# GpSimd subtracts the row maxima before one exponential per group, and the splits ahead of the first quad in another order

## Chip, core and metric

The kernel runs on one core of a Trainium2 chip. The metric is the device time of one execution in microseconds; the number given for the kernel before is the median of three runs. The engines are TensorE (PE, matmuls and transposes), VectorE (DVE), ScalarE (ACT) and GpSimd (POOL); SyncE (SP) issues the DMAs. Each engine works through its own list of instructions in order and waits on semaphores where it needs another engine's result.

## What is computed

Three layers in float32: local attention with summary tokens, a token and channel mixer, and a second channel mixer with shifted tokens.

```python
# attention: B=2, H=8, S=768, D=64, block=32, window=16
k_sum = k.reshape(B, H, nb, block, D).max(axis=3)
v_sum = v.reshape(B, H, nb, block, D).mean(axis=3)
scores_l = scale * np.matmul(q, k.transpose(0, 1, 3, 2))
...
scores_l_m = np.where(mask_l, scores_l, -1000000000.0)       # |i - j| < window
scores_all = np.concatenate([scores_l_m, scores_s], axis=-1)
scores_all = scores_all - np.max(scores_all, axis=-1, keepdims=True)
a = np.exp(scores_all)
a = a / (np.sum(a, axis=-1, keepdims=True) + 1e-09)
...
# mixer 1
h = np.maximum(xt @ w_tok1, 0.0) @ w_tok2
u = x + h.transpose(0, 2, 1)
h2 = np.maximum(u @ w_ch1, 0.0) @ w_ch2
x = u + h2
# mixer 2
k = np.maximum(xk @ w_k, 0.0)
v = k * k @ w_v
r = 1.0 / (1.0 + np.exp(-(xr @ w_r)))
out = r * v
```

## The kernel before

Every engine's list is written out by hand, and that order and the semaphores are all that sets the order of work. Large products are made of three matmuls: each operand is split into a high part (ScalarE or GpSimd, a copy to a rounded float32) and a low part (operand less high part, on VectorE or GpSimd); L1212 to L1214 multiply high by high, and the two mixed ones.

**Attention** goes by pairs of heads, p = 0 to 7, and each pair has three groups r = 0, 1, 2 of four blocks of 64 queries. G = 3p + r numbers the groups. A block's scores have 120 columns: 96 local keys and 24 summary keys. What the text calls a round is `pair(p, ...)` on each engine. Rounds 0 to 5 also prepare pair p+2 (turning q and k by transposes, cutting the key windows, summing the values); rounds 6 and 7 don't, and TensorE fills them with tiles of the token mixer.

In a round TensorE does, for each r: four transposes of the exponentials of group G (L1242), the scores of group G+3 (L1194), then at r=0 the transposes of k of pair p+2 (L1161, waiting for the load of kn), at r=1 those of q, at r=2 the matmul `sum_vs(p + 2)` (L1184), which needs GpSimd's summed values `v1`; then the products of group G with the values (L1264). VectorE does `maxima(G + 3)` (L854: mask added, negated scores into `s_sb[r]`, the negated row maximum into `nmx`), the row sums (L864) of group G, parts of the preparation, and the normalising. ScalarE copies the transposed exponentials out (L649), takes the exponentials of group G+2 (L616, one instruction per block, with `nmx` as its bias), and copies q, k and the summed values out (L596, L604, L609). GpSimd does in each round `sum_values(p + 2)` (three additions, L515, L517, L520, the first waiting for the load of v8), the low part of a piece of the token weights (L530), and `split_x(p)`, the low part of the attention output (L536). SP's list has in each round the spread of the summed values (L387), the loads of kn and qn (L367), v8 (L381), vw (L376) and a piece of the token weights (L417).

**Between attention and the channel mixer** TensorE computes the token tiles 0 to 7 (`token`, L1282 and L1212 to L1214), the hidden tiles of the second batch (`h1H`/`h1L` number 2 and 3), and then quad 0. A quad is seven products of quarter matrices (a Strassen-like scheme, `PRODUCTS` names the operands), in the order P1, P6, P2, P7, P5, P4, P3. Quad 0 has the token tiles 8 to 15 between its products; tile 8, behind the first product, needs both h1L of the second batch (`h1l_done`). The operands ucH and ucL (numbers 0 to 6) are split on ScalarE (`high_u`, L692) and VectorE (`low_u`, L970) from sums that VectorE makes (`combine_u`, L986). GpSimd's `split_w2(q)` (L566, L570) splits the w2 weights for quad q.

Of the kernel before, what the change touches and what calls it, by code (L numbers as in the profile page):

```python
# [7 lines left out]
F32 = mybir.dt.float32  # L8
F32R = mybir.dt.float32r
ALU = mybir.AluOpType  # L10
ACT = mybir.ActivationFunctionType
# [7 lines left out]
def build_program(nc, q, k, v, w_tok1, w_tok2, w_ch1, w_ch2, mu_k, mu_r, w_k, w_v, w_r, out):  # L19
    B, NH, S, D = q.shape  # L20
    P = 128
    DM = NH * D
    TOK = w_tok1.shape[1]
# [8 lines left out]
    COLS = LOC + NSUM  # L32
    NU = S // UQ
    GU = 4
# [20 lines left out]
    with ctx:  # L55
        def sem(name):
            return ctx.enter_context(nc.semaphore(name))
# [163 lines left out]
        ks_ready, kw_ready = sem("ks_ready"), sem("kw_ready")  # L221
        scores_done, max_begun = sem("scores_done"), sem("max_begun")
        max_done = sem("max_done")
        exp_done, t_done, aT_done = sem("exp_done"), sem("t_done"), sem("aT_done")
        av_done, norm_done = sem("av_done"), sem("norm_done")
        eps_done, rinv_done = sem("eps_done"), sem("rinv_done")
# [43 lines left out]
        def halves(ap):  # L270
            return ap.rearrange("p (a n) -> p a n", a=2)
# [198 lines left out]
        def _(pool):  # L470
# [48 lines left out]
                pool.wait_ge(vs_summed, p + 1)  # L519
                pool.tensor_tensor(v1[:, :, :], v2[:, :, 0, :], v2[:, :, 1, :], ALU.add).then_inc(v1_ready, 1)  # L520

            def pair(p, par, i=None):
                if i is not None:
                    sum_values(p + 2)
                    pool.wait_ge(wh_done, p + 1)
                    if par == 0:
                        hi, lo = wt1H[:, bass.ds(2 * i, 2), :], wt1L[:, bass.ds(2 * i, 2), :]
                    else:
                        hi, lo = wt2H[:, :, bass.ds(TOK * i, TOK)], wt2L[:, :, bass.ds(TOK * i, TOK)]
                    pool.tensor_tensor(lo, halves(stg[par][:, 0:512]), hi.bitcast(F32),  # L530
                                       ALU.subtract).then_inc(wl_done, 1)
                split_x(p)

            def split_x(p):
                pool.wait_ge(xh_done, 3 * p + 3)
# [1 line left out]
                                   ALU.subtract).then_inc(xl_done, 1)  # L537

            sum_values(0)
            sum_values(1)  # L540
            with pool.Fori(0, NP // 2 - 1) as i:
                for par in range(2):
                    pair(2 * i + par, par, i)
            pair(NP - 2, 0)
            split_x(NP - 1)

            def sums_w1(n):
# [28 lines left out]
            for q in range(NQ):  # L576
                if 1 <= q < NQ - 1:
                    sums_w1(q + 1)
                if q < 2:
                    pool.wait_ge(tok2_done, 2 * KT * (q + 1))  # L580
                wait_second(pool, q - 2)
                split_w2(q)

# [2 lines left out]
        def _(act):  # L586
# [23 lines left out]
                               ACT.Copy).then_inc(qbank_read, 1)  # L610

            def exps(G, r, par):
                act.wait_ge(max_done, GU * G + GU)
                for n in range(GU):

                    act.activation(e_sb[par][:, n, :], s_sb[r][:, n, :], ACT.Exp, bias=nmx[:, r, n:n + 1],  # L616
                                   scale=-1.0).then_inc(exp_done, 1)


            act.sem_inc(norm_done, 2)  # L620
# [92 lines left out]
            act.wait_ge(u_done, 2 * KT)  # L713
            high_u(0, 3)
            high_u(0, 4)
            high_u(0, 5)
            high_h1(2)
            high_u(0, 6)
            high_u(0, 2)
            high_h1(3)  # L720

            def mixed(g, which, dst, steps=range(KT + 1)):

# [89 lines left out]
        def _(dve):  # L813
# [103 lines left out]
            for part in range(2):  # L917

                loop = dve.Fori(0, NP // 2 - 1) if part == 0 else None
                i = loop.__enter__() if loop else NP // 2 - 1  # L920
                for par in range(2):
                    p = 2 * i + par
                    for r in range(NG):
                        G, gp = 3 * p + r, (3 * par + r) % 2
                        if part == 0 or par == 0:
                            maxima(G + 3, r, 1 - gp, GU * G + GU)
                        if part == 1 and 3 * par + r == 2 * NG - 1:
                            low_h1(0)
                            low_h1(1)


                        row_sums(G, r, gp)
                        if part == 0 and r == 0:
                            turn_out_k(p + 2, 0, 2 * p + 4)
                        elif part == 0 and r == 1:
                            summary_keys(p + 2)
                        elif part == 0:
                            high_wt(par, i)
                        invert(G, r)
                        if part == 0 and r == 0:  # L940
                            turn_out_k(p + 2, 1, 2 * p + 4)
                        elif part == 0 and r == 1:
                            cut_windows(par, 3 * p + 3)
                        normalise(G, p, r, gp)
                        if part == 0 and r == 1:
                            add_summaries(p + 2, par)
                        if r == NG - 1:
                            high_x(G, p)
                if loop:
                    loop.__exit__(None, None, None)  # L950
# [62 lines left out]
            for i in (4, 5, 6):  # L1013
                combine_u(0, i)
            low_u(0, 3)
            low_u(0, 4)
            low_u(0, 5)
            low_h1(2)
            low_u(0, 6)
            low_u(0, 2)  # L1020
            low_h1(3)

            def mixed(g, which, hi, lo, steps=range(KT + 1)):

# [133 lines left out]
        def _(pe):  # L1158
# [78 lines left out]
            def pair(p, par, prep):  # L1237
                for r in range(NG):
                    G, gp = 3 * p + r, (3 * par + r) % 2
                    pe.wait_ge(exp_done, GU * G + GU)  # L1240
                    for n in range(GU):
                        ins = pe.transpose(bT[gp][0:COLS, n * P:n * P + P], e_sb[gp][:, n, :], ident[:, :])  # L1242
                    ins.then_inc(t_done, 1)
# [195 lines left out]
```

## Time and profile before

| | us |
|---|---|
| median of 3 runs (lowest, highest) | 496.17 (495.71, 496.63) |
| the profiled execution, its own time | 496.88 |
| its span in the trace | 494.8 |
| TensorE busy / VectorE / ScalarE / GpSimd | 470.8 / 294.4 / 225.3 / 140.3 |
| 79.30 to 98.50 (rounds 6 and 7): TensorE busy of 19.20 | 18.51 |
| 143.90 to the end: TensorE busy of 350.90 | 346.35 |
| start: TensorE's six transposes of k at 14.54 | 1.51 |
| first round: VectorE's maxima of r=1 end | 26.3 |
| 112 to 118: VectorE's three operations of 768 columns beside GpSimd's w2 split (L970, L986, L986) | 1.33, 1.47, 2.05 |
| the same with GpSimd idle, duration / from one start to the next | 0.95 / 0.87 |

The page counts an engine as busy while an instruction of it runs. TensorE is busy for 95% of the span, so time can come from the stretches in which it waits, or runs at the lower clock: a matmul of 128x384 starts every 0.17 us at full clock and every 0.32 at half of it. The rows of the trace are read by what stands in brackets behind an instruction: the idle time of its engine ahead of it, and what ended it.

### The profile page before, as it was taken

The page shows a single profiled execution, that of the slowest core. Times are in us where ns is not written, and L with a number is a line of the kernel's source. Part 1 is how long each engine was busy: PE and PEld are TensorE (multiplying, and loading weights), DVE is VectorE, ACT ScalarE, POOL GpSimd, SP SyncE. Part 2 cuts the span into 40 slices and gives each one's busy share as a digit, 9 for nine tenths or more (in the row PEclk, how much of TensorE's full clock was granted, in tenths as well). Part 3 has the DMA queues.
Part 4 walks back from the last instruction along what each step waited for, and adds up shares of the span by engine and source line. Part 5 has one row for each costly group of instructions (what it writes and reads, how often), then busy time and mean ns, then how long its engine had stood idle before and what let it go on. Part 6 is the DMA issues. An engine that isn't in the chain of part 4 may idle for free.

```text
span 494.8 us, 8248 instructions
## 1 busy us (share of the span) xinstructions
PE 470.8 (95%) x2896; PEld 423.8 (86%) x2896; DVE 294.4 (59%) x672; ACT 225.3 (46%) x475; POOL 140.3 (28%) x147
## 2 busy tenths in 40 slices
PE   4888889997999999999999999999999999999996
PEld 4777778786999999999998998999889889989985
DVE  5588877479476656655646776576726246454521
ACT  3799887554233334232222342436535335344411
POOL 6354554164053356533526346000000000000000
PEclk9999999999899999999999999999999999999999
DMA  9999995302012121221203223230010010001001
GB/s 203 184 200 213 243 214 125 112 9 77 1 43 86 45 85 57 71 86 42 86 1 127 85 87 129 87 126 0 1 64 0 0 43 21 0 0 64 0 0 64
DMA packets 53465, 38.11 MB, mean 77 GB/s; under 512 B 21440, under 2 KB 45760, under 8 KB 53440
## 3 DMA queue, kind: packets, MB, share of 16 engines
q1 hardware_dynamic: 53440, 37.78, 30.1%
q8 instruction: 15, 0.25, 0.2%
q14 instruction: 10, 0.08, 0.1%
HBM read 33.43 MB, written 3.15 MB: 74 GB/s over the span
## 4 chain that ended last, share of the span: by engine, by line
PE 75%; SPq 6%; DVE 5%; issue 4%; DMA 4%; ACT 2%; POOL 2%; ACTq 0%; POOLq 0%; DVEq 0%
PE bank L1212 18%; PE bank L1214 18%; PE bank L1213 18%; PE bank L1345 12%; PE bank L1346 6%; DMA kn<-in_k_dram 3%; SPq L367 2%; SPq L376 2%; DVE w1L L962 1%; DVE ucL L970 1%; DMA v<-in_v_dram 1%; PE bank L1264 1%; DVE rL L1063 1%; SPq L387 1%; PE bank L1194 1%
## 5 line engine op out<-in xcount | busy, mean ns | idle before, releaser
L1212 PE MATMUL bank<-ucH,w1H 128*128 128x384 f32 x168 | 57.1, 340 | 0.6 <-DVE c L1058 0.4
L1214 PE MATMUL bank<-ucH,w1L 128*128 128x384 f32 x168 | 56.7, 337 | 0.0
L1213 PE MATMUL bank<-ucL,w1H 128*128 128x384 f32 x168 | 56.6, 337 | 0.0
L740 ACT ACTIVATE rH<-c 128x384 fp32r<-128x384 f32 x36 | 18.9, 526 | 69.3 <-DVE c L1058 69.3
L1214 PE MATMUL bank<-xkH,WkL 128*128 128x384 f32 x128 | 43.1, 336 | 0.0
L1212 PE MATMUL bank<-xkH,WkH 128*128 128x384 f32 x128 | 43.0, 336 | 0.0
L1213 PE MATMUL bank<-xkL,WkH 128*128 128x384 f32 x128 | 42.9, 335 | 0.0
L570 POOL TENSOR_TENSOR w2L<-stg,w2H 128x512 fp32r<-128x512 f32 x24 | 38.9, 1640 | 1.0
L1214 PE MATMUL bank<-WvH,k2L 128*128 128x512 f32 x96 | 37.8, 394 | 0.0
L1213 PE MATMUL bank<-WvL,k2H 128*128 128x512 f32 x96 | 37.8, 394 | 0.0
L1134 DVE SCALAR_TENSOR_TENSOR k<-bank,kr 128x384 f32<-128x384 f32 x32 | 17.8, 555 | 33.4 <-ACT kr L790 33.4
L1345 PE MATMUL bank<-rL,w2H 128*128 128x512 f32 x96 | 37.6, 392 | 0.0
L1345 PE MATMUL bank<-rH,w2H 128*128 128x512 f32 x96 | 37.6, 392 | 0.0
L1345 PE MATMUL bank<-rH,w2L 128*128 128x512 f32 x96 | 37.6, 392 | 0.0
L1212 PE MATMUL bank<-WvH,k2H 128*128 128x512 f32 x96 | 37.3, 389 | 0.0
L1212 PEld LDWEIGHTS bank<-ucH,w1H 128*128 128x128 f32 x168 | 31.8, 189 | 4.6 <-issue 1.4
L790 ACT ACTIVATE kr<-bank 128x384 f32<-128x384 f32 x32 | 15.6, 487 | 44.0 <-PE bank L1214 44.0
L555 POOL TENSOR_TENSOR w1S<-stg 128x256 f32<-128x256 f32 x12 | 10.5, 877 | 79.4 <-PE bank L1214 79.4
L1063 DVE SCALAR_TENSOR_TENSOR rL<-c,rH 128x384 fp32r<-128x384 f32 x36 | 24.6, 682 | 14.2 <-ACT rH L740 14.2
L1213 PEld LDWEIGHTS bank<-ucL,w1H 128*128 128x128 f32 x168 | 32.1, 191 | 0.0
L1214 PEld LDWEIGHTS bank<-ucH,w1L 128*128 128x128 f32 x168 | 31.7, 189 | 0.0
L616 ACT ACTIVATE e_sb<-s_sb,nmx 128x120 f32<-128x120 f32 x96 | 29.8, 382 | 3.3 <-DVE nmx L854 3.3
(141 smaller groups left out, 1202.3 us busy)
## 6 DMA issues: line engine op xcount, KB each, us to landing
stg<-in_moe_w_ch_dram SPq DMA_DIRECT2D x24, 512.0 KB, 3.4
vw<-in_v_dram SPq DMA_DIRECT2D x16, 240.0 KB, 4.6
kn<-in_k_dram SPq DMA_DIRECT2D x16, 192.0 KB, 3.8
qn<-in_q_dram SPq DMA_DIRECT2D x16, 192.0 KB, 4.1
v<-in_v_dram SPq DMA_DIRECT2D x16, 192.0 KB, 4.6
out_dram<-o_sb SPq DMA_DIRECT2D x12, 256.0 KB, 2.0
stg<-in_moe_w_k_dram SPq DMA_DIRECT2D x4, 512.0 KB, 3.5
stg<-in_moe_w_v_dram SPq DMA_DIRECT2D x4, 512.0 KB, 4.2
```

Source lines behind the costliest of these rows:

```text
L555: pool.tensor_tensor(s1, a21, a22, ALU.add).then_inc(w1s_done, 1)
L570: pool.tensor_tensor(lo[:, part], stg[slot][:, part], hi[:, part].bitcast(F32), ALU.subtract).then_inc(wb_split, 1)
L616: act.activation(e_sb[par][:, n, :], s_sb[r][:, n, :], ACT.Exp, bias=nmx[:, r, n:n + 1], scale=-1.0).then_inc(exp_done, 1)
L740: act.activation(rH[slot][:, f, half * GR:half * GR + GR], src, ACT.Relu).then_inc(rh_done, 1)
L790: act.activation(kr[f % 2][:, :], bank[f % 2][:, 0:GR], ACT.Relu).then_inc(kr_done, 1)
L1063: dve.scalar_tensor_tensor(out=rL[slot][:, f, half * GR:half * GR + GR], in0=src, scalar=0.0, in1=hi.bitcast(F32), op0=ALU.max, op1=ALU.su ...
L1134: dve.scalar_tensor_tensor(out=k2[f % 2][:, :], in0=bank[f % 2][:, 0:GR], scalar=0.0, in1=kr[f % 2][:, :], op0=ALU.max, op1=ALU.mult).then ...
L1212: pe.matmul(dst, wH, mH, start=start, stop=False, **more)
L1213: pe.matmul(dst, wH, mL, start=False, stop=False, **more)
L1214: return pe.matmul(dst, wL, mH, start=False, stop=stop, **more)
L1345: pe.matmul(wide, w, r[slot][:, f, 0:512], start=begin, stop=end, skip_group_check=True)
L1346: ins = pe.matmul(side, w, r[slot][:, f, 512:S], start=begin and d % 2 == 0, stop=end, skip_group_check=True)
```

## The change

In attention GpSimd gets a subtraction for each group (`below_max`): it waits for the group's four maxima, subtracts the broadcast `nmx` from all 480 columns of `s_sb[r]` in place, and ScalarE then takes one exponential of 480 columns without a bias, where it took four of 120. GpSimd's loop is written out, and the order in a round is new: subtraction r=0, the split of x of the round before, subtraction r=1, the sum of the values, subtraction r=2, the low part of the token weights. The semaphore `exp_done` counts groups instead of blocks.

Ahead of the first quad, ScalarE and VectorE take h1H and h1L number 2 and 3 earlier in their lists, and GpSimd's split of w2 for quad 0 waits for the second product of that quad (`prod_done`, P6) instead of for token tile 7.

```diff
+            def below_max(G, r):
+
+                pool.wait_ge(max_done, GU * G + GU)
+                pool.tensor_tensor(s_sb[r][:, :, :], s_sb[r][:, :, :],
+                                   nmx[:, r, :].unsqueeze(2).to_broadcast([P, GU, COLS]),
+                                   ALU.subtract).then_inc(sub_done, 1)
...
-            def pair(p, par, i=None):
+            def pair(p, par, i=None, earlier=True):
+                for r in range(NG):
+                    below_max(3 * p + r + 3, r)
+                    if r == 0 and earlier:
+                        split_x(p - 1)
+                    if i is not None and r == 1:
+                        sum_values(p + 2)
                 if i is not None:
-                    sum_values(p + 2)
...
+                    low_wt(p, par, i)
...
             sum_values(0)
+            below_max(0, 0)
+            below_max(1, 1)
             sum_values(1)
-            with pool.Fori(0, NP // 2 - 1) as i:
-                for par in range(2):
-                    pair(2 * i + par, par, i)
+            below_max(2, 2)
+            for p in range(NP - 2):
+                pair(p, p % 2, p // 2, p > 0)
             pair(NP - 2, 0)
+            split_x(NP - 2)
             split_x(NP - 1)
...
-                if q < 2:
-                    pool.wait_ge(tok2_done, 2 * KT * (q + 1))
+                if q == 0:
+                    pool.wait_ge(prod_done, P6)
+                elif q == 1:
+                    pool.wait_ge(tok2_done, NGR * KT)
...
             def exps(G, r, par):
-                act.wait_ge(max_done, GU * G + GU)
-                for n in range(GU):
-
-                    act.activation(e_sb[par][:, n, :], s_sb[r][:, n, :], ACT.Exp, bias=nmx[:, r, n:n + 1],
-                                   scale=-1.0).then_inc(exp_done, 1)
+                act.wait_ge(sub_done, G + 1)
+                act.activation(e_sb[par][:, :, :], s_sb[r][:, :, :], ACT.Exp, scale=-1.0).then_inc(exp_done, 1)
...
             high_u(0, 4)
+            high_h1(2)
             high_u(0, 5)
-            high_h1(2)
             high_u(0, 6)
+            high_h1(3)
             high_u(0, 2)
-            high_h1(3)
```

On GpSimd, one round of the loop before (round 0, the even one; v8, v4, v2 and v1 are the steps of the sum of values):

```order
L515 TENSOR_TENSOR v4_80<-v8_79 96x512
L516 ISA
L517 TENSOR_TENSOR v2_81<-v4_80 96x256
L518 REGISTER_ALU
L519 REGISTER_ALU
L520 TENSOR_TENSOR v1_82<-v2_81 96x128
L525 REGISTER_ALU
L530 ISA
L530 TENSOR_TENSOR wt1L_52<-stg0_55,wt1H_51 128x512
L535 ISA
L536 ISA x2
L536 TENSOR_TENSOR xL_50<-u_114,xH_49 128x768
```

On GpSimd, one round after the change (round 1):

```order
L526 TENSOR_TENSOR s_sb0_89<-s_sb0_89,nmx_63 128x480
L551 TENSOR_TENSOR xL_50<-u_114,xH_49 128x768
L526 TENSOR_TENSOR s_sb1_90<-s_sb1_90,nmx_63 128x480
L516 TENSOR_TENSOR v4_80<-v8_79 96x512
L518 TENSOR_TENSOR v2_81<-v4_80 96x256
L521 TENSOR_TENSOR v1_82<-v2_81 96x128
L526 TENSOR_TENSOR s_sb2_91<-s_sb2_91,nmx_63 128x480
L536 TENSOR_TENSOR wt2L_54<-stg1_56,wt2H_53 128x2x256
```

Three subtractions are new, and the sum of the values, which opened the round, stands behind the subtraction of r=1 and the split of x.

On VectorE, ahead of the first quad (ucT the sums, ucL the low parts of the operands, h1L1 the low parts of the second batch's hidden tiles), before:

```order
L986 TENSOR_TENSOR ucT0_99<-u_114,ucT0_99 128x768
L970 TENSOR_TENSOR ucL0_100<-ucT0_99,ucH0_98 128x768 x3
L913 SCALAR_TENSOR_TENSOR h1L1_120<-bank6,h1H1_119 128x512
L970 TENSOR_TENSOR ucL0_100<-ucT0_99,ucH0_98 128x768
L970 TENSOR_TENSOR ucL0_100<-u_114,ucH0_98 128x768
L913 SCALAR_TENSOR_TENSOR h1L1_120<-bank7,h1H1_119 128x512
```

and at the same place of VectorE's list after the change:

```order
L1003 TENSOR_TENSOR ucT0_99<-u_114,ucT0_99 128x768
L987 TENSOR_TENSOR ucL0_100<-ucT0_99,ucH0_98 128x768
L930 SCALAR_TENSOR_TENSOR h1L1_120<-bank6,h1H1_119 128x512
L987 TENSOR_TENSOR ucL0_100<-ucT0_99,ucH0_98 128x768 x2
L930 SCALAR_TENSOR_TENSOR h1L1_120<-bank7,h1H1_119 128x512
L987 TENSOR_TENSOR ucL0_100<-ucT0_99,ucH0_98 128x768
L987 TENSOR_TENSOR ucL0_100<-u_114,ucH0_98 128x768
```

The last h1L now has two operand splits behind it instead of ahead of it, and the first one two more. ScalarE's list is changed in the same way.

## Rows read from the trace of the kernel before

**Rows 1.** Stages: stretch, length; busy PE, PEld, DVE, ACT, POOL; PEclk, DMA share, GB/s.

```profile
19.90:79.30 59.40, 52.17 (x574) 44.50 (x573) 47.21 (x229) 52.52 (x141) 29.35 (x28) 0.97 1.12 208
...
120.70:127.90 7.20, 4.18 (x16) 3.91 (x15) 4.00 (x6) 1.11 (x3) 0.00 (x0) 0.76 0.00 0
```

**Rows 2.** Timeline, TensorE in attention: start, duration, instruction, [idle before, what ended it].

```profile
28.07 0.40 PE L1184 MATMUL bank<-v,sel 96*24 96x128 f32 x2
...
47.69 0.40 PE L1184 MATMUL bank<-v,sel 96*24 96x128 f32 x2
...
51.35 0.87 PE L1161 MATMUL bank<-ident,kn 128*128 128x128 f32 x6 [0.97 <-DMA kn<-in_k_dram]
52.15 0.74 PE L1264 MATMUL bank<-vw,aT 120*64 120x65 f32 x16
52.82 0.66 PE L1242 MATMUL bank<-ident,e_sb 128*120 128x128 f32 x4
...
55.22 0.73 PE L1264 MATMUL bank<-vw,aT 120*64 120x65 f32 x16
...
57.35 0.40 PE L1184 MATMUL bank<-v,sel 96*24 96x128 f32 x2
...
78.83 0.40 PE L1184 MATMUL bank<-v,sel 96*24 96x128 f32 x2
```

**Rows 3.** Timeline, VectorE: the last instruction of the maxima of r=0 and r=1.

```profile
52.23 0.07 DVE L854 DVE_READ_ACCUMULATOR2_ANT nmx<- 128x1 f32 x1
...
55.54 0.08 DVE L854 DVE_READ_ACCUMULATOR2_ANT nmx<- 128x1 f32 x1
```

**Rows 4.** Timeline, GpSimd: end of the first sum of values, and a round.

```profile
12.97 0.45 POOL L520 TENSOR_TENSOR v<-v 96x128 f32<-96x128 f32 x1
...
51.97 1.82 POOL L536 TENSOR_TENSOR xL<-u,xH  x1 [0.62 <-DVE xH L884]
54.46 1.28 POOL L515 TENSOR_TENSOR v<-v 96x512 f32<-96x512 f32 x1 [0.67 <-DMA v<-in_v_dram]
...
56.71 0.45 POOL L520 TENSOR_TENSOR v<-v 96x128 f32<-96x128 f32 x1 [0.16 <-POOL v L517]
```

**Rows 5.** Timeline, ScalarE at the start: exponentials, then the summed values.

```profile
12.64 1.25 ACT L616 ACTIVATE e_sb<-s_sb,nmx 128x120 f32<-128x120 f32 x4 [3.31 <-DVE nmx L854]
14.13 0.27 ACT L609 ACTIVATE vsb<-bank 24x128 f32<-24x128 f32 x1 [0.24 <-PE bank L1184]
```

**Rows 6.** Timeline, TensorE in the sixth round, around the longest wait.

```profile
71.51 0.87 PE L1161 MATMUL bank<-ident,kn 128*128 128x128 f32 x6 [1.71 <-DMA kn<-in_k_dram]
...
72.99 1.11 PE L1242 MATMUL bank<-ident,e_sb 128*120 128x128 f32 x4
...
76.70 0.73 PE L1264 MATMUL bank<-vw,aT 120*64 120x65 f32 x16
```

**Rows 7.** Timeline, TensorE around the first products of quad 0.

```profile
120.68 0.49 PE L1282 MATMUL bank<-ident,u 128*128 128x128 f32 x3
124.19 0.69 PE L1212 MATMUL bank<-wt2H,h1H 128*128 128x384 f32 x1 [3.02 <-DVE h1L L913]
...
127.90 0.49 PE L1282 MATMUL bank<-ident,u 128*128 128x128 f32 x3
...
130.33 0.49 PE L1282 MATMUL bank<-ident,u 128*128 128x128 f32 x3
```

**Rows 8.** Timeline, ScalarE, GpSimd and VectorE ahead of quad 0.

```profile
120.47 0.59 ACT L640 ACTIVATE h1H<-bank 128x512 fp32r<-128x512 f32 x1
...
113.05 3.86 POOL L570 TENSOR_TENSOR w2L<-stg,w2H 128x512 fp32r<-128x512 f32 x2
...
110.24 0.96 DVE L986 TENSOR_TENSOR ucT<-u 128x768 f32<-128x768 f32 x1
...
115.68 2.05 DVE L986 TENSOR_TENSOR ucT<-u 128x768 f32<-128x768 f32 x1
...
123.46 0.68 DVE L913 SCALAR_TENSOR_TENSOR h1L<-bank,h1H 128x512 fp32r<-128x512 f32 x1
```

More of the change, by code:

```diff
@@ L223, in build_program @@
         max_done = sem("max_done")
+        sub_done = sem("sub_done")
         exp_done, t_done, aT_done = sem("exp_done"), sem("t_done"), sem("aT_done")
@@ L520, in sum_values, with low_wt @@
                 pool.tensor_tensor(v1[:, :, :], v2[:, :, 0, :], v2[:, :, 1, :], ALU.add).then_inc(v1_ready, 1)
-            def pair(p, par, i=None):
-                if i is not None:
-                    sum_values(p + 2)
[L525 to L532, printed above, removed]
+            def below_max(G, r):
[3 more added lines that the diff above has]
+                                   ALU.subtract).then_inc(sub_done, 1)
+            def low_wt(p, par, i):
+                pool.wait_ge(wh_done, p + 1)
+                if par == 0:
+                    hi, lo = wt1H[:, bass.ds(2 * i, 2), :], wt1L[:, bass.ds(2 * i, 2), :]
+                else:
+                    hi, lo = wt2H[:, :, bass.ds(TOK * i, TOK)], wt2L[:, :, bass.ds(TOK * i, TOK)]
+                pool.tensor_tensor(lo, halves(stg[par][:, 0:512]), hi.bitcast(F32),
+                                   ALU.subtract).then_inc(wl_done, 1)
+            def pair(p, par, i=None, earlier=True):
[5 more added lines that the diff above has]
+                        sum_values(p + 2)
+                if i is not None:
+                    low_wt(p, par, i)
             def split_x(p):
@@ L925, in _ @@
                         if part == 0 or par == 0:
-                            maxima(G + 3, r, 1 - gp, GU * G + GU)
+                            maxima(G + 3, r, 1 - gp, G + 1)
                         if part == 1 and 3 * par + r == 2 * NG - 1:
@@ L1015, in _ @@
             low_u(0, 3)
+            low_h1(2)
             low_u(0, 4)
             low_u(0, 5)
-            low_h1(2)
+            low_h1(3)
             low_u(0, 6)
             low_u(0, 2)
-            low_h1(3)
             def mixed(g, which, hi, lo, steps=range(KT + 1)):
@@ L1239, in pair @@
                     G, gp = 3 * p + r, (3 * par + r) % 2
-                    pe.wait_ge(exp_done, GU * G + GU)
+                    pe.wait_ge(exp_done, G + 1)
                     for n in range(GU):
```

## Prediction

> **What bounds the kernel now.** I read four views in this order. First the busy time by stage [rows 1]: in the stretch from 19.90 to 79.30 us, the looped part of attention, TensorE (52.17 of 59.40), ScalarE (52.52) and the DMA engines (share 1.12) are all close to full, while GpSimd is busy for 29.35. So no engine there has much room, and a gain on ScalarE alone is a gain only if nothing else sets the round. From 120.70 to 127.90 us TensorE is busy for 4.18 of 7.20 at a mean granted clock of 0.76. That is the one open gap behind attention; in the last 350.90 us of the span TensorE was busy for 346.35 (table of the profile).
>
> Second, TensorE's timeline [rows 2], to see what paces a round, that is one pair of heads (three groups). The sum of the values (L1184) is issued once a round: at 28.07 in the first and at 78.83 in the sixth, so a round takes (78.83 - 28.07)/5 = 10.15 us. What ends TensorE's longest wait in a round is the load of kn: 0.97 us at 51.35 [rows 2], 1.71 at 71.51 [rows 6]. TensorE's waits for ScalarE are 0.23 us at most in the loop.
>
> Third, VectorE and GpSimd in the same round [rows 3, 4], because the edit puts GpSimd between them and ScalarE. Fourth, the stretch before the first quad [rows 7, 8]: TensorE waits 3.02 us, until 124.19, for h1L, and starts again at half pace.
>
> **The change, part by part.** (a) *One exponential for four.* Four of 120 columns take 1.25 us [rows 5]. One of 480 columns takes at most what 128x512 takes, 0.59 [rows 8]. That saves 0.65 us for each of 24 groups, 15.6 us of ScalarE's time. Its worth is another matter: TensorE waits for kn, not for ScalarE, so inside the loop I book nothing for it; what would be late next is the load. After the loop, from 79.3 us, TensorE was back to back (18.51 us busy of 19.20, table), so nothing there either.
>
> (b) *24 subtractions on GpSimd.* The trace of before has none. Nearest above is 96x512 with two inputs in 1.27 us (L515); 96x128 takes 0.45 [rows 4]. That is 0.18 us plus 2.13 ns a column, so 1.20 us for 480 columns. Bounds: 0.45, the shortest two-input row, below; 1.93 above, which is half of the 3.86 us that two w2L subtractions of 512 columns took beside a busy VectorE (L570) [rows 8]. I take 1.20, the loop's own rows being of that kind. GpSimd's round grows from 2.5 (values) + 1.27 (512 columns of a token weight) + 1.82 (split of x, L536) = 5.6 us to 5.6 + 3.6 = 9.2.
>
> (c) *What stands behind a subtraction.* GpSimd works in order, and the sum of values for the next-but-one pair now stands behind the subtraction of group r=1, which waits for VectorE's maxima of that group. TensorE's L1184 waits for those values, and behind L1184 stand the products with the values of r=2 and the whole next round. In the round of before the maxima of r=1 end at 55.62 and L1184 starts at 57.35, that is 1.73 us later [rows 2, 3]. After the change it needs 0.1 (semaphore) + 1.20 (subtraction) + 2.70 (three additions, 54.46 to 57.16 [rows 4]) + 0.1 = 4.1 us. TensorE is therefore held for about 2.4 us in each of the six rounds that sum values, and the wait for kn (0.97) then disappears into it.
>
> (d) *The new round.* Call T the end of a sum of values. Two chains lead to the next one. By data: L1184 at T+0.1; to the products of r=0, 52.15 - 47.69 - 0.97 = 3.49 [rows 2]; from their start to the end of the maxima of r=1, 55.62 - 52.15 = 3.47 [rows 2, 3]; then 0.1 + 1.20 + 2.75. Sum 11.1; VectorE is in that order still at the maxima of r=0 when it should take up the row sums, which adds 0.4: 11.5. By GpSimd's own order: the maxima of r=0 end at 52.31, that is 4.62 after L1184, so at T+4.7 [rows 2, 3]; subtraction r=0 to T+6.0; the split of x 1.82 (1.55 in other rounds), to T+7.8; subtraction r=1 to T+9.1; the values to T+11.85. The later one counts: 11.85 us, against 10.15.
>
> (e) *Clock.* A hold of 2.4 us is longer than any in the loop of before, where the wait of 1.71 us at 71.51 was followed by half pace: the same stretch, from the transposes of one group to the next products with values, took 76.70 - 72.99 = 3.71 us there and 55.22 - 52.82 = 2.40 at full clock [rows 2, 6]. After the wait of 0.97 there was none. If each hold is followed by such a fall, 1.31 us come on top of the data chain: 11.5 + 1.3 = 12.8 us a round. The Trainium skill ("TensorE: Matmul & The Clock Gate", section "What's actually happening") says that the gate passes 1.2 GHz after idling and 2.4 GHz after being busy; by that rule the fall belongs to the forecast, and without it the sum is that of the first rival.
>
> (f) *Start.* ScalarE takes the first exponentials before it copies the first summed values out, and SP's first spread and its loads of the next pairs wait for that copy. Before, the copy began at 14.13. Now the values end at 13.42, the subtraction at 14.7, the exponential at 15.3 [rows 4, 5]: 1.2 us later, for TensorE, VectorE and SP alike. Then the first round: its maxima of r=1 (26.3 before, table) end at 27.5, the subtraction at 28.8, the values at T1 = 31.5. L1184 goes from 28.07 to 31.6, 3.5 us later, the 1.2 included.
>
> (g) *To the end of attention.* The sixth sum of values ends at 31.5 + 5 x 12.8 = 95.5, L1184 at 95.6 against 78.83: +16.8; one more fall of the clock follows, +1.3: +18.1. From there to the first quad TensorE's work is the same as before, and the split of x before the token stage stays where it was, waiting for VectorE.
>
> (h) *The splits before the first quad.* TensorE waits for the last h1L, which before stood last on both engines. Its h1H began at 120.47 only because ScalarE had another split in front of it; TensorE had finished the tile before the six matmuls of the first product, which take 1.05 us and end at 120.68: at some 119.7 [rows 7, 8]. Now h1H can run from 119.8 to 120.4. VectorE's h1L stood at 123.46 behind two splits of 0.87 more than now, and its chain had been stretched by GpSimd's w2 split, which is moved behind the quad's second product: 2.05 instead of 0.96 for the same number of columns [rows 8], and with the two others of that stretch (table) 2.0 us in all. 123.46 - 1.73 - 2.0 = 119.7, so h1H sets it: h1L from 120.45 to 121.1, where TensorE is ready at 120.93, a quarter of a microsecond after it starts the transposes of 120.68. The wait all but goes, and with it the half pace: the stretch 120.68 to 127.90 took 7.22 us and the same one a product later 2.43 [rows 7], so -4.8, less 0.2 left of the wait: -4.6. Next late are the two splits put behind (ready at 121.9 and 122.8; their products come after 128). The w2 split now runs from 123.4 to some 128; it is read from 144 on, and until 129 VectorE has only operations with a PSUM operand there, which in the trace keep 0.56 us beside it.
>
> Beside a row: VectorE's ucT took 2.05 us while GpSimd's w2 split ran, and 0.96 without [rows 8]. The Trainium skill ("GPSIMD Engine Reference", section "1. Specifications") says why this may happen: the two engines share their SBUF interfaces, and instructions of VectorE with two SBUF inputs or in a two-port mode collide with GpSimd's. That speaks for (h) and against (b): if it struck the subtractions too, at 1.93 each, the round by GpSimd's order would be 13.3 instead of 11.85.
>
> **Sum.** Profiled execution 496.88 + 18.1 - 4.6 = 510.4; it stood 0.7 above the median of the runs, so 509.7.
>
> **The rivals.** *The clock holds.* Everything as above, but the half pace does not come: T6 = 31.5 + 5 x 11.85 = 90.75, L1184 at 90.85, +12.0; 496.2 + 12.0 - 4.6 = 503.6. For it: VectorE's chain, not TensorE's, sets 11.85, and part of a fall would hide in it. Against: [rows 6]. *The clock stays low.* In the first 20 us TensorE was busy about two thirds of the time and its six transposes of 128x128 at 14.54 took 1.51 us (table) instead of 0.87. If the loop fell into that state, a round of some 8.6 us of TensorE work would near 14 us: 31.5 + 5 x 14 = 101.5, +22.8 +1.3, 515.7. *GpSimd is quick* (0.6 us a subtraction): data chain 10.9, order chain 10.65, first round 1.2 us earlier; 30.3 + 5 x 10.9 = 84.8, +6.1, 497.7. *The other side, faster:* the held L1184 is absorbed, since loads of kn pace the round anyway and no hold is added; then only the start's 1.2 stays, 496.2 + 1.2 - 4.6 = 492.8. This decides at a round of 10.15 + (4.6 - 3.5)/5 = 10.4 us, so it needs a subtraction and a sum of values that together take 2.6 us where the rows say 3.9; the additions alone take 2.7, more than the 1.73 there is. *The quad's gain fails* (another operand is late in place of h1L): 514.3 with the forecast's rounds.
>
> **How the numbers follow.** Forecast (rounds of about 12.8, 507 to 513) 0.50; clock holds (501 to 507) 0.22; clock stays low 0.06; gain in the quad missing 0.05; quick GpSimd, between 497.2 and 501, 0.09; within 0.2% (495.2 to 497.2, about what a measurement can tell from no change) 0.02; faster 0.06. The range 500 to 514.5 leaves out the low cases, the clock that stays low and some of the missing gain. Slower 0.92, same 0.02, faster 0.06.
>
> **What would show it.** Right: waits of TensorE at L1201 (the new line of L1184) for GpSimd's last addition, 2 us or more in each of six rounds; subtractions near 1.2 us; L1201 at about 31.6 in the first round and 12 to 13 us from one to the next; granted clock under 1 behind each hold; no wait for kn; ScalarE's busy time down by some 15 us with no gain; the wait at 124.19 gone from before the first quad. Wrong: rounds of 10 us with a kn wait left; subtractions under 0.7 us; a granted clock of 1 with rounds near 11.9; or a wait before token tile 8 for another operand.

## The result: 9.7 us slower, in two groups of times

| | median us (lowest, highest) | ratio to before (95% interval) |
|---|---|---|
| before | 495.94 (494.04, 496.63) | |
| after | 505.59 (501.91, 510.57) | 1.0174 (1.0132 to 1.0216) |

The ratio leaves out the execution of 510.57 us, which is over 1.5% slower than the fastest of its kernel; the medians have all. The forecast was 509.7, range 500 to 514.5. The four executions of the changed kernel took 501.91, 501.93, 509.25 and 510.57 us: two groups, and none near the median. The profiled one took 501.93, span 500.2, so it answers for the lower group. Line numbers are those of the changed kernel: L1201 is the sum of values on TensorE (L1184 before), L526 the subtraction.

The stages first, in the columns of [rows 1]:

```profile
19.90:79.30 59.40, 45.78 (x495) 39.51 (x496) 45.91 (x206) 38.58 (x79) 41.32 (x39) 0.94 0.82 195
79.30:98.50 19.20, 16.79 (x185) 14.19 (x184) 14.79 (x73) 11.57 (x24) 13.63 (x13) 1.00 0.56 140
```

In the first stretch ScalarE is busy for 13.9 us less than in [rows 1], the DMA share fell from 1.12 to 0.82, and TensorE is busy for 6.4 us less and gets less far: five sums of values fall into it, where there were six. Neither ScalarE nor the loads pace it now. TensorE's timeline says what does. All six sums of values, and the transposes of k that come behind one of them:

```profile
31.33 0.39 PE L1201 MATMUL bank<-v,sel 96*24 96x128 f32 x2 [2.35 <-POOL v L521]
...
43.67 0.40 PE L1201 MATMUL bank<-v,sel 96*24 96x128 f32 x2 [2.34 <-POOL v L521]
...
46.03 0.82 PE L1178 MATMUL bank<-ident,kn 128*128 128x128 f32 x6
...
54.54 0.40 PE L1201 MATMUL bank<-v,sel 96*24 96x128 f32 x2 [2.34 <-POOL v L521]
...
65.46 0.40 PE L1201 MATMUL bank<-v,sel 96*24 96x128 f32 x2 [2.52 <-POOL v L521]
...
67.00 1.90 PE L1211 MATMUL bank<-kw,qbd 128*128 128x120 f32 x8
68.70 1.49 PE L1178 MATMUL bank<-ident,kn 128*128 128x128 f32 x6
...
77.96 0.39 PE L1201 MATMUL bank<-v,sel 96*24 96x128 f32 x2 [2.35 <-POOL v L521]
...
88.70 0.39 PE L1201 MATMUL bank<-v,sel 96*24 96x128 f32 x2 [2.35 <-POOL v L521]
```

In [rows 2] the same matmul has no bracket at all, and the brackets of kn, there 0.97 us and more, are gone here. Each round holds TensorE for 2.35 us until GpSimd's last addition. The rounds are 12.34, 10.87, 10.92, 12.50 and 10.74 us, 11.47 on average against 10.15. The two long ones are those in which the clock fell: in the round that begins at 65.46 the scores take 1.90 us and the six transposes 1.49, as in [rows 6], while at 46.03 the transposes take 0.82. The two long rounds take 12.42 us in the mean and the three others 10.84, so a fall costs 1.6 us here.

GpSimd in the round that ends at 54.54:

```profile
48.95 1.55 POOL L551 TENSOR_TENSOR xL<-u,xH 128x768 fp32r<-128x768 f32 x1
50.47 0.99 POOL L526 TENSOR_TENSOR s_sb<-s_sb,nmx 128x480 f32<-128x480 f32 x1
51.42 1.27 POOL L516 TENSOR_TENSOR v<-v 96x512 f32<-96x512 f32 x1
52.77 1.12 POOL L518 TENSOR_TENSOR v<-v 96x256 f32<-96x256 f32 x1
53.96 0.45 POOL L521 TENSOR_TENSOR v<-v 96x128 f32<-96x128 f32 x1
```

From the split of x on it is the chain of the forecast without a gap: split of x, subtraction r=1, three additions, and 0.13 us later TensorE. The middle addition takes 1.12 us, not 0.73; at that moment VectorE cuts the key windows, and that copy takes 1.48 us, twice what it took before (0.73). After the change, and the same two in the kernel before (VectorE, GpSimd):

```profile
51.83 1.48 DVE L854 COPY kw<-kt 128x1152 f32<-128x1152 f32 x1
```

```profile
27.77 0.73 DVE L837 COPY kw<-kt 128x1152 f32<-128x1152 f32 x1
...
55.82 0.73 POOL L517 TENSOR_TENSOR v<-v 96x256 f32<-96x256 f32 x1
```

At the start, ScalarE's first copy of summed values stands at 14.97, behind the exponential (compare [rows 5]), and TensorE waits for it:

```profile
14.35 0.60 ACT L634 ACTIVATE e_sb<-s_sb 128x480 f32<-128x480 f32 x1 [5.10 <-POOL s_sb L526]
14.97 0.27 ACT L629 ACTIVATE vsb<-bank 24x128 f32<-24x128 f32 x1
...
15.39 1.51 PE L1178 MATMUL bank<-ident,kn 128*128 128x128 f32 x6 [1.34 <-ACT vsb L629]
```

Ahead of the first quad the wait of [rows 7] is gone (TensorE), and VectorE's chain shows both edits: 768 columns in 0.95 us each, and the last h1L waiting for its h1H, no longer the other way round:

```profile
130.40 0.49 PE L1299 MATMUL bank<-ident,u 128*128 128x128 f32 x3
...
133.14 0.49 PE L1299 MATMUL bank<-ident,u 128*128 128x128 f32 x3
...
124.51 0.95 DVE L1003 TENSOR_TENSOR ucT<-u 128x768 f32<-128x768 f32 x1
...
130.17 0.69 DVE L930 SCALAR_TENSOR_TENSOR h1L<-bank,h1H 128x512 fp32r<-128x512 f32 x1 [0.64 <-ACT h1H L657]
```

From one token tile's transposes to the next it is 2.74 us where it was 7.22. So the account of the profiled execution is: the last sum of values 9.87 us later (78.83 to 88.70), 4.48 gained ahead of the first quad, span 5.4 longer.

### The profile page after: what moved, and what is told of

The parts are those of the page before. It is cut to its first block, busy times and chain, and to the rows that moved or that the text cites. A ratio compares the mean times of both kernels' runs of the same rounds, so it can differ in the third digit from the quotient of the medians.

```text
span 500.2 us, 8148 instructions
## 1 busy us (share of the span) xinstructions
PE 469.8 (94%) x2896; PEld 423.5 (85%) x2896; DVE 298.2 (60%) x672; ACT 212.8 (43%) x403; POOL 164.0 (33%) x171
## 4 chain that ended last, share of the span: by engine, by line
PE 80%; POOL 8%; DVE 4%; issue 4%; ACT 1%; DMA 1%; SPq 1%; DVEq 0%; POOLq 0%; ACTq 0%
PE bank L1229 18%; PE bank L1231 18%; PE bank L1230 18%; PE bank L1362 12%; PE bank L1363 6%; POOL s_sb L526 2%; PE bank L1211 2%; POOL v L516 2%; PE bank L1281 2%; POOL xL L551 2%; POOL v L518 2%; PE bank L1178 1%; DMA v<-in_v_dram 1%; PE bank L1259 1%; DVE s_sb L871 1%
## 5 line engine op out<-in xcount | busy, mean ns | idle before, releaser
L588 POOL TENSOR_TENSOR w2L<-stg,w2H 128x512 fp32r<-128x512 f32 x24 | 37.5, 1586 | 1.0
L1211 PE MATMUL bank<-kw,qbd 128*128 128x120 f32 x192 | 29.5, 306 | 2.2 <-ACT qbd L616 2.1
```

Of the source, the lines that this page charges most:

```text
L588: pool.tensor_tensor(lo[:, part], stg[slot][:, part], hi[:, part].bitcast(F32), ALU.subtract).then_inc(wb_split, 1)
L1211: ins = pe.matmul(bS[gp][:, COLS * n:COLS * n + COLS], qbd[par][:, t, :], kw[par][:, t, :], start=True, stop=True)
```

## The experiments

The first four ran side by side with the kernel before, whose median was 496.31 us there; the next four beside it at 496.58, the last three beside it at 495.94. Ratios are to the kernel before of the same group, and medians of different groups are compared with that in mind.

**The second half of the change alone.** The kernel before with the diff's last parts: h1 order and the w2 split's wait.

```diff
-                if q < 2:
-                    pool.wait_ge(tok2_done, 2 * KT * (q + 1))
+                if q == 0:
+                    pool.wait_ge(prod_done, P6)
+                elif q == 1:
+                    pool.wait_ge(tok2_done, NGR * KT)
...
+            high_h1(2)
             high_u(0, 5)
-            high_h1(2)
             high_u(0, 6)
+            high_h1(3)
             high_u(0, 2)
-            high_h1(3)
...
```

> The kernel before with only the second half of the change: h1H and h1L number 2 and 3 earlier on ScalarE and VectorE, and GpSimd's w2 split of quad 0 behind the quad's second product. Theory: the wait of 3.02 us for h1L and the half pace behind it are all that the edit touches, so 496.0 - 4.5 = 491.5 us, ratio 0.991. In the trace no wait of TensorE over 0.3 us before token tile 8, and attention unchanged, with the sum of values of the first round at about 28.1 and of the sixth at about 78.8. Rival: the gain seen in the changed kernel depended on its later arrival there, or is given back in quad 0 by the w2 split running beside VectorE; then 493 to 496.

Measured 492.27 us (491.67 to 493.81), ratio 0.9919 (0.9896 to 0.9943). The gain does not need the late arrival: 4.0 us by the medians. In its trace the stretch ahead of tile 8 takes 2.72 us (121.65 to 124.37), and from there to the end 367.3 us where the kernel before took 366.9, so quad 0 gives next to nothing back. This is the fastest of the versions that compute everything as before, beside one below that is equal to it.

**The attention half alone.** The changed kernel with those parts taken back.

```diff
-                if q == 0:
-                    pool.wait_ge(prod_done, P6)
-                elif q == 1:
-                    pool.wait_ge(tok2_done, NGR * KT)
+                if q < 2:
+                    pool.wait_ge(tok2_done, 2 * KT * (q + 1))
...
```

> The changed kernel with the order ahead of the first quad and the w2 split's wait as in the kernel before: the attention half of the change alone. Theory: the two halves add, so this costs what the changed kernel costs and 4.5 us more: 506.4 in executions with few falls of the clock, up to 514 in those with many, median near 510. Rival, the halves interact (a late attention changes what is waited for ahead of quad 0): under 503 or over 515.

Measured 507.19 us (506.32 to 507.70 in four, 520.03 in one), ratio 1.0214 (1.0186 to 1.0242): within the range, below the median I named. The old wait is back in full:

```profile
133.50 0.69 PE L1227 MATMUL bank<-wt2H,h1H 128*128 128x384 f32 x1 [3.01 <-DVE h1L L928]
```

The stretch that took 2.74 us takes 7.50 here (130.00 to 137.50), so the second half is worth the same behind this attention. The medians do not show it well (507.19 against 505.59 and, run again, 506.83), because the number of falls of the clock differs between executions: in this profile one round of five is long, 12.34 us, and there is one more fall behind the last sum of values.

**Filling TensorE's wait.** Transposes of the identity that nobody reads, work without a result:

```diff
                     if prep and r == NG - 1:
+                        pe.wait_ge(max_done, GU * (G + 2) + GU)
+                        for n in range(16):
+                            pe.transpose(bS[gp][:, 0:P], ident[:, :], ident[:, :])
                         sum_vs(p + 2, 5 * (p + 2) + 2)
```

> The changed kernel, in which TensorE fills most of its wait for the summed values with 16 transposes of the identity that nobody reads (about 2.1 us, into a score bank that is free by then), in each of six rounds. They add work and no result. Theory (the hold lets the granted clock fall, in some rounds of an execution and not in others, which is also why the changed kernel's times lie in two groups, 501.9 and 509 to 510.6): no fall of the clock in the loop, every round 10.8 to 11.0 us, the profile's two falls of 1.6 us each gone, so 498.5 to 499.5, and all executions within 1 us of one another. Rival (the clock falls for another reason, or the spread of the times is of another kind): rounds of 12.4 us stay, and the times go on lying between 502 and 511.

Measured 498.92 us, and six executions from 498.14 to 499.42; ratio to before 1.0049 (1.0026 to 1.0071). Adding some 11.5 us of useless work (sixteen transposes take 1.91 us, six times) makes the changed kernel faster and its spread 1.3 us instead of 8.7. The stage, and the first and last sum of values:

```profile
19.90:79.30 59.40, 54.79 (x617) 48.40 (x616) 49.11 (x221) 40.97 (x83) 43.56 (x41) 1.00 0.92 205
```

```profile
30.61 0.39 PE L1201 MATMUL bank<-v,sel 96*24 96x128 f32 x2 [0.62 <-POOL v L521]
...
85.07 0.39 PE L1201 MATMUL bank<-v,sel 96*24 96x128 f32 x2 [0.61 <-POOL v L521]
```

Granted clock 1.00 in this stretch, rounds of (85.07 - 30.61)/5 = 10.89 us, and still a rest of the hold. So the loss has two parts, and both are shown: the later sum of values itself, which remains here, with most of the wait filled, and the clock, which does not. Against the second half alone (492.27) the hold and the start cost 6.7 us; the falls cost the changed kernel another 3 to 12.

**No subtraction.** The row maximum is left out of the exponentials' arguments, so this one computes the softmax without it; ScalarE has its one exponential per group, GpSimd the order of before.

```diff
...
-                act.wait_ge(sub_done, G + 1)
+                act.wait_ge(max_done, GU * G + GU)
                 act.activation(e_sb[par][:, :, :], s_sb[r][:, :, :], ACT.Exp, scale=-1.0).then_inc(exp_done, 1)
```

> The changed kernel without the 24 subtractions, so the row maximum is left out of the exponentials' arguments; ScalarE waits for the maxima and takes one exponential of 480 columns per group, and GpSimd's order in a round is that of the kernel before (values, token weight, split of x). Theory (the subtractions' place ahead of the values is the cost, and ScalarE's 15.6 us are worth nothing because the load of kn paces the rounds): waits for kn are back, the rounds are near 10 us, the start is not later than before, and the time is that of the second half of the change alone, 491.5, within 1.5 us. Rival (ScalarE did pace the loop together with the load): rounds of 9.2 to 9.6 us and 486 to 489.

Measured 491.50 us (490.21 to 492.27), ratio 0.9897 (0.9873 to 0.9920). That is 0.8 us from the second half alone, inside both intervals: the exponentials take 14.3 us of ScalarE's time instead of 29.7, and the gain is 0.8 us by the medians, which the intervals do not tell from nothing. The trace shows why, TensorE's waits for kn are back:

```profile
28.48 0.40 PE L1193 MATMUL bank<-v,sel 96*24 96x128 f32 x2
...
51.92 0.87 PE L1170 MATMUL bank<-ident,kn 128*128 128x128 f32 x6 [2.06 <-DMA kn<-in_k_dram]
...
78.53 0.39 PE L1193 MATMUL bank<-v,sel 96*24 96x128 f32 x2 [0.15 <-POOL v L521]
```

Rounds of 10.01 us, against 10.15 in the kernel before.

**The values earlier in GpSimd's list.** The same operations as in the changed kernel, in another order.

```diff
                     below_max(3 * p + r + 3, r)
-                    if r == 0 and earlier:
-                        split_x(p - 1)
-                    if i is not None and r == 1:
+                    if i is not None and r == 0:
                         sum_values(p + 2)
                 if i is not None:
                     low_wt(p, par, i)
+                split_x(p)
...
```

> The changed kernel with GpSimd's order in a round put so that the sum of values stands behind the subtraction of r=0 and ahead of that of r=1 (then subtraction r=2, token weight, split of x); the same operations, none added or taken out. Theory (it is the place of the values behind the maxima of r=1 that holds TensorE, not GpSimd's load): the holds of 2.35 us go, the waits for kn come back, rounds of 10.1 to 10.4 us, 492.5 to 494.5 us, near the second half of the change alone (492.3) plus the 0.8 us of the later start. Rival (GpSimd with 24 subtractions is too full, or slows VectorE, wherever the values stand): rounds of 10.8 us or more and 498 us or more.

Measured 494.94 us (493.48 to 496.25 in twelve), ratio 0.9968 (0.9945 to 0.9991). Just above the window I gave, far from the rival's 498. Two things move, the values ahead of the subtraction of r=1 and the split of x to the end of the round, and this run does not part them. GpSimd has the same work and TensorE is held for 0.8 us instead of 2.35, with waits for kn again between:

```profile
28.27 0.40 PE L1199 MATMUL bank<-v,sel 96*24 96x128 f32 x2
...
52.57 0.87 PE L1176 MATMUL bank<-ident,kn 128*128 128x128 f32 x6 [0.73 <-DMA kn<-in_k_dram]
...
59.68 0.40 PE L1199 MATMUL bank<-v,sel 96*24 96x128 f32 x2 [0.86 <-POOL v L521]
...
80.28 0.40 PE L1199 MATMUL bank<-v,sel 96*24 96x128 f32 x2 [0.80 <-POOL v L521]
```

Rounds of 10.40 us. By the medians the order is worth 11.9 us, the falls of the clock that it brings included (494.9 against 506.8, the changed kernel's second measurement below, from another group). What stays is in the view of the waits (engine, line, waited for: total, times, longest), 20 to 90 us of this kernel. ScalarE now waits for the subtractions, but TensorE's own waits in the loop name the values, the load of kn and VectorE's copies of kt:

```profile
ACT e_sb L632 <- POOL s_sb L526: 14.7, 18, 1.5
...
PE bank L1199 <- POOL v L521: 4.1, 5, 0.9
...
PE bank L1176 <- DMA kn<-in_k_dram: 2.9, 5, 0.8
PE bank L1176 <- DVE kt L841: 2.6, 6, 0.7
```

The holds of 0.8 us are not the subtraction's alone. The profile of the kernel with only the h1 order changed (below), whose attention is that of the kernel before, has them too, and rounds of (80.35 - 28.39)/5 = 10.39 us:

```profile
28.39 0.39 PE L1184 MATMUL bank<-v,sel 96*24 96x128 f32 x2 [0.80 <-POOL v L520]
...
80.35 0.39 PE L1184 MATMUL bank<-v,sel 96*24 96x128 f32 x2 [0.79 <-POOL v L520]
```

So what exactly makes the values-early kernel 2.7 us slower than the second half alone stays open.

**The h1 order alone, and the w2 wait alone.** The kernel before with one of the two parts of the first experiment's diff.

> The kernel before with only the new order of h1H and h1L ahead of the first quad; GpSimd's w2 split stays where it was, beside VectorE. Theory: VectorE's chain is still stretched by 2.0 us, so the last h1L ends at 123.46 - 1.73 + 0.68 = 122.4 in the old clock of the trace, TensorE waits 1.5 us instead of 3.0; 1.5 us gained if the clock falls all the same, 3.0 if it holds: 493 to 494.5 against 496.0. Rival (the order does all of it): 491.7.

Measured 493.17 us (489.68 to 495.03), ratio 0.9931 (0.9900 to 0.9961). VectorE is stretched as before, TensorE waits 1.29 us, and the clock stays up (two timelines, VectorE and TensorE):

```profile
117.11 2.05 DVE L986 TENSOR_TENSOR ucT<-u 128x768 f32<-128x768 f32 x1
...
123.89 0.45 PE L1212 MATMUL bank<-wt2H,h1H 128*128 128x384 f32 x1 [1.29 <-DVE h1L L913]
```

> The kernel before with only GpSimd's w2 split of quad 0 moved behind the quad's second product; the order of the splits stays. Theory: VectorE's three operations of 768 columns take 0.95 us each instead of 1.33, 1.47 and 2.05, its last h1L is no longer late through its own chain but through h1H, which starts at 120.47, and ends near 122.1; TensorE waits some 1.2 us, 493 to 494.5. Rival (VectorE is not slowed by GpSimd but by something else there): the three durations stay and 496.

Measured 492.72 us (491.80 to 493.93), ratio 0.9917 (0.9886 to 0.9949). The same two places:

```profile
114.54 0.95 DVE L988 TENSOR_TENSOR ucT<-u 128x768 f32<-128x768 f32 x1
...
121.96 0.45 PE L1214 MATMUL bank<-wt2H,h1H 128*128 128x384 f32 x1 [1.01 <-DVE h1L L915]
```

One wait moved on GpSimd takes 1.1 us off one of VectorE's sums, which settles that GpSimd's w2 split was what stretched it. Each part alone gets 3.4 to 3.9 of the 4.0 us by the medians. In the traces the stretch of 7.22 us takes 4.01 with the order alone, 3.73 with the wait alone and 2.72 with both: 3.2, 3.5 and 4.5 us. The wait of 3.0 us becomes 1.3 or 1.0, and since the clock does not fall behind that (granted clock 1.00), the half pace goes with either.

**Filler ahead of the transposes of k,** on top of the second half alone: six unread transposes at r=0.

```diff
                     if prep and r == 0:
+                        pe.wait_ge(max_done, GU * (G + 2) + GU)
+                        for n in range(6):
+                            pe.transpose(bS[gp][:, 0:P], ident[:, :], ident[:, :])
                         turn_k(p + 2, par, 16 * (p - par) + 64, 5 * (p + 2))
```

> The second half of the change alone, and six transposes of the identity that nobody reads on TensorE ahead of the transposes of k in each of the six rounds (0.8 us, into a score bank that is free by then); added work without a result. Theory (the waits for kn of 1.6 to 2.1 us let the clock fall in about one round of an execution; 0.8 us of work in them keeps it up and costs nothing where the wait is longer): 490.5 to 491.8 against 492.3, with less spread. Rival (the loads of kn pace the loop and a fall of the clock hides in the next wait): no change within 0.2%, or slower by up to 2 us from the rounds whose wait is shorter than 0.8.

Measured 492.14 us (490.67 to 493.17), ratio 0.9908 (0.9874 to 0.9942), against 492.27: no difference, and no smaller spread. The same 10 us of TensorE (stretch, length, busy time, granted clock, DMA share, GB/s), first of the second half alone, then of this one:

```profile
50.00:60.00 10.00, 7.96 (x85) 0.83 1.07 201
```

```profile
50.00:60.00 10.00, 8.71 (x101) 1.00 1.12 208
```

The fall that the profile of the second half alone has in a round of 11.96 us (49.22 to 61.18) is absent here, and that round takes 10.56 (47.88 to 58.44). The two profiled spans differ by 1.5 us (491.7 and 490.2), the medians by 0.1, so what this fall is worth in other executions the times do not tell. Two profiles do not say whether the transposes kept the clock up or whether it would not have fallen.

**The changed kernel again.**

> The changed kernel itself once more, on the same chip as the two kernels of this call, for its spread. Theory (two or more falls of the clock in the loop, their number differing by execution, 1.6 us each): 502 to 511, spread over some us, where the kernel with filler transposes had 498.1 to 499.4. Rival (the first four times were scattered by something else): all within 1.5 us of one another.

Measured 506.83 us, ratio 1.0215 (1.0166 to 1.0265); the six times are 503.65, 503.72, 504.27, 509.39, 509.94 and 510.15, two groups again. Of ten executions of the changed kernel five lie in each. The mean granted clock, which every execution has, goes with the group: 0.980 to 0.993 in the lower, 0.968 to 0.971 in the upper. The profiled one took 510.15, so it answers for the upper group. From its timeline of TensorE, and from its stages (the same columns):

```profile
66.55 0.61 PE L1201 MATMUL bank<-v,sel 96*24 96x128 f32 x2 [2.34 <-POOL v L521]
...
80.36 0.62 PE L1201 MATMUL bank<-v,sel 96*24 96x128 f32 x2 [2.35 <-POOL v L521]
...
93.94 0.62 PE L1201 MATMUL bank<-v,sel 96*24 96x128 f32 x2 [2.34 <-POOL v L521]
...
138.58 0.49 PE L1299 MATMUL bank<-ident,u 128*128 128x128 f32 x3
```

```profile
40.00:50.00 10.00, 7.46 (x90) 1.00 0.65 173
...
80.00:90.00 10.00, 9.58 (x86) 0.66 0.51 130
```

The holds are the same 2.34 us; the rounds are 12.38, 10.87, 12.31, 13.81 and 13.58. Four of five are long, two by 1.5 us and two by 2.7 to 3.0: there the sum of values itself takes 0.61 us instead of 0.39, so the clock was down already when the hold ended. From the last one to the transposes ahead of tile 8 it is 44.64 us, where the 501.93 execution took 41.70 (88.70 to 130.40). So five of six holds have a fall with them, where the 501.93 one had two of six.

**The start.** On ScalarE, with the filler transposes kept:

```diff
+            turn_out_vs(0, 0)
             exps(0, 0, 0)
-            turn_out_vs(0, 0)
```

> The changed kernel with the 16 filler transposes per round, and on ScalarE the first copy of summed values ahead of the first exponential. Theory (the start's share of the loss is the copy's wait for the first subtraction, 0.8 to 1.0 us by the trace, and it goes through to the end because TensorE's transposes of k of pair 1 wait for the copy): 498.0, which is 0.8 to 1.0 below 498.9, with the transposes of k waiting 0.45 us for the copy instead of 1.38. Rival (the start is made up for in the first round, or the exponential that now comes later holds something else): 498.9.

Measured 499.97 us (497.54 to 501.11), not below the 498.92 of the filler kernel, which did not run beside it; the ratios to the kernel before are 1.0088 (1.0059 to 1.0118) and 1.0049. The spread is 3.6 us with the same filler, so the 1.3 above is not to be relied on. In the trace TensorE waits 0.45 us for the copy instead of 1.38, and the first sum of values of the loop comes at 29.66 instead of 30.61 and the last at 84.08 instead of 85.07, the 1.0 us expected. The times do not confirm it; the two were not run side by side, and how much of the start reaches the end stays open.

**Values early and start mended.** The order of GpSimd's list from above with this swap.

> The kernel with the values ahead of the subtraction of r=1, and the first copy of summed values ahead of the first exponential: the best form with the subtraction on GpSimd. Theory: 0.8 to 1.0 below the 494.9 of the kernel with the values early, so 494.0, and not below the 492.3 of the second half alone, because ScalarE still waits for subtractions and the rounds stay at 10.3 to 10.4 us. Rival (with the start mended the saved ScalarE time shows): 491 or less.

Measured 493.49 us (492.48 to 495.88 in twelve), ratio 0.9966 (0.9948 to 0.9984): as expected, between the changed kernel and the second half alone. The ratio is that of the values early without this swap (0.9968), so the times do not show the start's microsecond here either, though in the trace the first and last sums of values come 0.9 and 1.2 us earlier. The subtraction on GpSimd has no form among those run here that beats leaving the exponentials as they were.

## Why the prediction was right

The sign, the hold and its place held; the sizes did not all, and that 509.7 meets the upper group so closely is luck (e).

- **(a) ScalarE's saving.** 0.60 us for one exponential of 480 columns (0.59 assumed), 14.3 us for all instead of 29.8. Worth nothing in the changed kernel, and no more than 0.8 us by the medians without the subtraction. Right.
- **(b) The subtraction.** 0.99 us in all 24, against 1.20: the interpolation was too dear by a fifth. Whether the broadcast operand is the reason is not shown; the same line gives 1.82 us for the split of x, which has two full inputs of 768 columns and took 1.55 in some rounds.
- **(c) The hold.** 2.35 us in six rounds, against 2.4, and the waits for kn gone. Right, partly by two errors that cancel: subtraction 0.2 less, additions 3.0 us instead of 2.7.
- **(d) The round at full clock.** 10.84 us against 11.85. This is the mis-sized term. Two subtractions are on GpSimd's order chain, 0.95 us from one start to the next where 1.3 each was booked with the semaphore (-0.6); the split of x took 1.55 in that round, not 1.82 (-0.3); and the maxima of r=0 end 4.25 us after the sum of values, not 4.62 (-0.3 in the chain; the view of VectorE below). In the round of [rows 3] VectorE still had maxima of r=2 to take until 49.47, 1.8 us after the sum of values; here they ended 0.3 us after it. The additions gave 0.2 back.

```profile
47.84 0.08 DVE L871 DVE_READ_ACCUMULATOR2_ANT nmx<- 128x1 f32 x1
```

- **(e) The clock.** A fall costs 1.5 to 1.6 us, and up to 3.0 where the clock is down before the hold ends, against 1.3. That each hold would have one was wrong: two of six in one execution, five of six in another, two of six in the profile of the attention half alone. The rule that the forecast leant on for it does not tell these apart, as the holds are the same 2.35 us. The forecast's 509.7 lies in the upper group (509.3 to 510.6), and the rival with the clock held, 503.6, in the lower (501.9 to 504.3), but both meet them by errors that cancel. In the 510.15 execution the rounds without falls were 5.0 us shorter in all than the 5 x 11.85 of (d), and the falls took 11.7 us where the forecast has 6.1 for them (5 x 0.95 + 1.3). In the 501.93 one the same 5.0 stand against 3.2 us of falls that the rival leaves out. Giving every hold a fall at one price was the step that failed, and the two cases had to be told apart not by kernel but by execution.
- **(f) The start.** 0.84 us at the first copy (14.13 to 14.97) against 1.2, and the first hold ended at 31.33 against 31.6.
- **(g) The end of attention.** The last sum of values +9.9 us in the 501.93 execution and +15.1 in the 510.15 one, against +16.8. Behind it the first has no fall and the second one of 2.9 us, against 1.3.
- **(h) The quad.** -4.5 us against -4.6, h1L waiting for h1H and not for its own chain, as worked out. Not foreseen: either edit alone gets 3.2 to 3.5 of the 4.5.

GpSimd and VectorE collided, but not where the forecast's aside put it. By the Trainium skill ("GPSIMD Engine Reference", section "1. Specifications") GpSimd shares its SBUF interfaces with VectorE and contends with VectorE's instructions that are in a two-port mode or have two SBUF inputs. This case's traces agree for VectorE's sums beside the w2 split (2.05 us, 0.95 with the split moved), and fit it for the middle addition (1.12 us, not 0.73) beside the copy of the windows (1.48, not 0.73), though no row says in which mode the copy runs. The first addition, which overlaps the same copy, kept its 1.27 us, and the subtractions of this kernel their 0.99.

## What to carry to other kernels

Before giving an in-order engine a step that waits, read what stands behind it in its list and who waits for that: here the six holds of 2.35 us came from the order of GpSimd's list, not from the 24 us of new work. An engine that is nearly 90% busy is not for that the one that paces: 15 us off ScalarE were worth under 1 us while the loads set the round. A wait on TensorE is to be priced with and without a fall of the clock behind it, and where that is in the balance, a single execution says little; look at the spread.

## What the runs showed of the hardware

- The same program, with the same holds of 2.35 us, had the clock fall with two of six holds in one profile and with five of six in another, and its ten times lay in two groups of five (501.9 to 504.3 and 509.3 to 510.6). With useless transposes in the hold the clock stayed up in the loop, and six executions lay within 1.3 us, six of a like kernel within 3.6.
- Waits of 1.0 and 1.3 us on TensorE ahead of the first quad left the clock up; the one of 3.0 us was followed by half pace in both kernels that have it. In the loop half pace also followed waits for kn of 1.71 us [rows 6] and 2.06 us (the kernel without the subtraction).
- GpSimd subtracted a broadcast operand from 480 columns in 0.99 us in all 24 cases of the changed kernel, where two full inputs of 512 columns took 1.27. With the values early, one subtraction a round took 1.17.
- GpSimd and VectorE delay each other: the addition of 256 columns went from 0.73 to 1.12 us and the copy beside it from 0.73 to 1.48, while the addition of 512 columns that overlaps the same copy stayed at 1.27.
